# Sliding-window attention ahead of two expert layers: one merged block of probabilities a head, and a masked copy of it on GpSimd and VectorE

## The chip, the cores and the metric

The kernel runs on one core of one Trainium2 chip. The metric is the time of one execution on the device in microseconds (us), the median of several runs. The engines go by short names: PE is TensorE, DVE is VectorE, ACT is ScalarE, POOL is GpSimd, SP is SyncE, which here only issues DMAs.

## The reference

Three layers in a row over 3072 tokens. The attention comes first, over 4 batches of 768 positions with 8 heads of 64:

```python
scores = scale * np.matmul(q, k.transpose(0, 1, 3, 2))
is_sink = pos[None, :] < int(n_sink)          # n_sink = 4
rel = pos[:, None] - pos[None, :]
in_window = (rel >= 0) & (rel < int(window))  # window = 128
scores = np.where(is_sink | in_window, scores, -1000000000.0)
a = np.exp(scores - np.max(scores, axis=-1, keepdims=True))
a = a / (np.sum(a, axis=-1, keepdims=True) + 1e-09)
return np.matmul(a, v).astype(np.float32)
```

Its output, one row of 512 a token, goes through `x @ w_in` (512 to 1024), `h * softmax(h)`, a layer norm scaled with `g_ln` and `@ w_out` (1024 to 512). The third layer picks one of 8 experts for each token by `argmax(x @ w_gate)` and gives `gate * relu(x @ w1[e]) @ w2[e]`.

## The kernel before

**Tiles.** The 3072 tokens are 24 tiles of 128, six (NQ) to a batch. With a window of 128, a tile of 128 queries needs the keys of its own tile, those of the tile before it in the batch (its neighbour) and the 4 sinks. A head's scores are one block of 128x260: neighbour (0:128), sinks (128:132), own (132:260). The first tile of a batch has no neighbour; there the block is computed with other keys and masked out.

**One repetition t** of the phase that the change touches does three things beside each other: the attention of tile a = t + 1, the first layer (m1, 24 matmuls of 512 columns, and the softmax and norm behind it) of tile t, and the second matmul (m2, 48 matmuls of 260 columns) of tile t - 1. Repetition -1 has the attention of tile 0 alone, repetition 0 attention and m1. The loop is written out, so each engine has one long list in a fixed order. Numbers are split in a high and a low part for matmuls that keep fp32's precision (KH/KL, qs, xTh/xTl, LTh/LTl): ACT makes the high part, DVE or POOL the low one by subtraction.

**Attention of a tile**, in pairs of heads p = 0 to 3: PE computes the scores (`qk`, lines 1216 and 1217), DVE adds the mask and takes the maximum (`mask_scores`, line 857), ACT takes the exponential with its sum (`exps`, line 605), DVE inverts the sum (`guard` and `reciprocals`, lines 866 and 874), POOL multiplies the 260 columns of each head with the inverse (`normalise`, line 450). PE transposes neighbour and own block of both heads into one PSUM bank PT (`flip`, lines 1226 and 1227: four transposes), ACT copies the bank to `pts` (`move_pt`, line 613), and at the repetition's end PE multiplies with v (`pv`, lines 1241 and 1243), 16 matmuls, two a head. POOL's `copy_sinks` (lines 459 and 461) gathers the sinks' probabilities for `flip_sinks` and `sinks` on PE.

**PE's order** in a repetition, `iteration` below: m1 0 to 12, qk 1, m1 12 to 18, flip 0, qk 2, m1 18 to 24, rank, flip 1, qk 3, m2 0 to 18, flip 2, m2 18 to 36, flip 3, m2 36 to 48, flip_sinks, pv 0 to 3, flip_solu 0 (line 1318), sinks, flip_solu 1, qk 0 of the next tile. flip_solu reads `ubuf`, which POOL's `norm_solu` (lines 467 to 473) finishes after `copy_sinks`. Behind it POOL sends a row (line 480) and makes a low part of K (`split_low`, line 444).

**v** has two buffers; the tile's own v and the neighbour's. SP loads the next tile's v when all pv of the tile before it are done (`weighted`). DVE's `split_q_low` (line 976) makes the low part of q for a later tile, from SBUF to SBUF.

## Time and profile before

| what | value |
|---|---|
| median of 3 runs | 890.19 us (889.38 to 891.42) |
| the profiled execution's own time | 890.03 us |
| its span, first to last instruction | 888.3 us |
| mean granted clock of TensorE | 0.975 of full speed |
| PE, PE weight load | 833.9 us (94%), 710.8 us (80%) |
| DVE, ACT, POOL | 458.8 (52%), 465.8 (52%), 371.7 (42%) |
| transposes of probabilities, lines 1226 and 1227 | 16 a tile |
| granted clock, 100 to 480 us | 1.00 |

The attention phase with the first expert layer lasts until about 480 us, the rest is the third layer. Times of instructions are counted from the span's start. Matmuls are pipelined: each takes about 270 ns from its start to its end, and the distance between two starts is what it costs PE's queue. In a timeline the columns are start, duration, engine, line, operation, what it writes and reads, shapes and count, and in brackets the idle time ahead of it with what ended it.

### The profile page before, as it was taken

How to read it: one execution, taken by the hardware profiler on the slowest of the kernel's cores; microseconds unless marked ns; L12 is line 12 of the kernel's file. 1: busy time of each engine (PE TensorE's matmuls, PEld its weight loads, DVE VectorE, ACT ScalarE, POOL GpSimd, SP SyncE). 2: the span in 40 equal slices, each digit the busy share in tenths (PEclk: the TensorE clock that was granted, in tenths of full speed). 3: DMA queues.
4: the chain of work that ended last, by engine and by line, in shares of the span. 5: the costliest groups of instructions: out<-in, count | busy, mean ns of one | idle time of the engine just before them, and what ended most of it. 6: DMA issues, size and time to landing. Idle time of an engine off the chain costs nothing.

```text
span 888.3 us, 17276 instructions
## 1 busy us (share of the span) xinstructions
PE 833.9 (94%) x5349; PEld 710.8 (80%) x5350; DVE 458.8 (52%) x1553; ACT 465.8 (52%) x1063; POOL 371.7 (42%) x498
## 2 busy tenths in 40 slices
PE   3899999999999999999997479999999999999995
PEld 2679888999888999888996458888888888887884
DVE  4776677776677776776776541232321412345220
ACT  5665666665666665666654243342432633556221
POOL 5875655556655556555543403030040400307100
PEclk9899999999999999999999679999999999999998
DMA  9742343332334223433105294161251711634110
GB/s 277 208 110 62 81 112 94 86 73 73 89 98 113 74 73 73 106 88 82 26 24 202 72 339 169 40 223 47 70 195 36 233 36 42 224 111 139 47 38 21
DMA packets 39022, 95.63 MB, mean 108 GB/s; under 512 B 5677, under 2 KB 7725, under 8 KB 38960
## 3 DMA queue, kind: packets, MB, share of 16 engines
q1 hardware_dynamic: 30624, 74.62, 30.0%
q0 software_dynamic: 4160, 12.61, 3.6%
q10 hardware_dynamic: 4176, 7.63, 3.1%
q8 instruction: 31, 0.51, 0.3%
q14 instruction: 31, 0.25, 0.1%
HBM read 80.14 MB, written 15.76 MB: 108 GB/s over the span
## 4 chain that ended last, share of the span: by engine, by line
PE 80%; DVE 5%; ACT 5%; issue 3%; POOL 2%; DMA 2%; SPq 1%; ACTq 1%; POOLq 0%; DVEq 0%
PE XB L1303 15%; PE HB L1431 14%; PE HB L1277 14%; PE bank L1453 12%; PE bank L1457 6%; PE bank L1241 3%; PE bank L1441 3%; PE bank L1226 2%; PE bank L1243 2%; PE bank L1227 2%; DVE LTl L925 2%; PE HB L1318 2%; PE bank L1216 2%; PE bank L1217 2%; ACT LTh L655 2%
## 5 line engine op out<-in xcount | busy, mean ns | idle before, releaser
L450 POOL TENSOR_SCALAR prob<-prob,rinv 128x260 f32<-128x260 f32 x192 | 91.2, 487 | 173.9 <-DVE rinv L874 173.9
L562 POOL DMA_INDIRECT out<-yr,ids x28 | 28.3, 1011 | 225.6 <-issue 225.3
L605 ACT ACTIVATE prob<-prob,nmax 128x260 f32<-128x260 f32 x192 | 96.8, 507 | 42.8 <-DVE nmax L857 41.0
L1187 DVE TENSOR_TENSOR hTl<-bank,hTh 128x512 fp32r<-128x512 f32 x56 | 38.0, 689 | 152.8 <-ACT hTh L821 149.8
L539 POOL TENSOR_TENSOR WL<-est,WH 128x1024 fp32r<-128x1024 f32 x24 | 58.5, 2465 | 71.1 <-ACT WH L685 71.0
L816 ACT ACTIVATE hbuf<-HB 128x512 f32<-128x512 f32 x56 | 33.4, 596 | 85.1 <-PE HB L1431 85.1
L613 ACT COPY pts<-bank 128x512 f32<-128x512 f32 x96 | 55.9, 582 | 41.7 <-PE bank L1227 41.4
L857 DVE CUSTOM_DVE_ANT_0 prob<-bank,mask 128x260 f32<-128x260 f32 x192 | 74.6, 425 | 4.2 <-PE bank L1217 3.0
L1019 DVE TENSOR_TENSOR WL<-est,WH 128x1024 fp32r<-128x1024 f32 x40 | 50.2, 1287 | 51.4 <-ACT WH L685 51.2
L925 DVE TENSOR_TENSOR LTl<-HB,LTh 128x512 fp32r<-128x512 f32 x48 | 33.1, 689 | 84.3 <-ACT LTh L655 84.3
L685 ACT CAST WH<-est 128x1024 fp32r<-128x1024 f32 x64 | 63.2, 1046 | 21.6 <-issue 12.7
L834 ACT ACTIVATE yr<-bank,gates 128x512 f32 x28 | 19.3, 689 | 103.7 <-PE bank L1457 103.7
L1216 PE MATMUL bank<-KH,qs 128*128 128x260 f32 x192 | 57.9, 322 | 10.7 <-DVE qs L976 10.5
L1453 PE MATMUL bank<-WH,hTh 128*128 128x512 f32 x224 | 64.2, 409 | 0.0
L1431 PE MATMUL HB<-WH,x2h 128*128 128x512 f32 x224 | 62.3, 400 | 1.6 <-DVE x2l L1170 1.6
L1431 PE MATMUL HB<-WL,x2h 128*128 128x512 f32 x224 | 62.2, 400 | 0.0
L1453 PE MATMUL bank<-WL,hTh 128*128 128x512 f32 x224 | 62.0, 399 | 0.0
L1431 PE MATMUL HB<-WH,x2l 128*128 128x512 f32 x224 | 61.7, 397 | 0.0
L444 POOL TENSOR_TENSOR KL<-kraw,KH 128x1056 fp32r<-128x1056 f32 x24 | 59.2, 2466 | 4.7 <-ACT KH L592 4.1
L1303 PE MATMUL XB<-WOL,LTh 128*128 128x260 f32 x384 | 60.2, 291 | 0.0
L1303 PE MATMUL XB<-WOH,LTl 128*128 128x260 f32 x384 | 60.2, 290 | 0.0
L1277 PE MATMUL HB<-WIH,xTh 128*128 128x512 f32 x192 | 54.0, 403 | 4.3 <-DVE LTl L925 4.1
(169 smaller groups left out, 2085.2 us busy)
## 6 DMA issues: line engine op xcount, KB each, us to landing
est<-w SPq DMA_DIRECT2D x64, 512.0 KB, 5.0
kraw<-kT SPq DMA_DIRECT2D x48, 264.0 KB, 4.3
qraw<-qT SPq DMA_DIRECT2D x48, 256.0 KB, 5.0
xs<-routed ACTq DMA_DIRECT2D x29, 257.0 KB, 2.7
vt<-v SPq DMA_DIRECT2D x24, 256.0 KB, 3.1
routed<-padrow SPq DMA_DIRECT2D x8, 257.0 KB, 3.4
wst<-w_in SPq DMA_DIRECT2D x4, 512.0 KB, 6.8
wso<-w_out SPq DMA_DIRECT2D x4, 512.0 KB, 6.7
```

The costliest lines, as they stand in the source:

```text
L444: pool.tensor_tensor(KL[:, :, cols], kraw[par][:, :, :], KH[:, :, cols], ALU.subtract).then_inc(k_low, 1)
L450: pool.tensor_scalar(prob[:, h, :], prob[:, h, :], rinv[:, h:h + 1], 1.0, ALU.mult, ALU.mult).then_inc(normed, 1)
L539: pool.tensor_tensor(WL[par][:, c, :], est[c][:, :], WH[par][:, c, :], ALU.subtract).then_inc(ew_lowp, 1)
L605: act.activation(prob[:, h, :], prob[:, h, :], ACT.Exp, bias=nmax[:, h:h + 1], scale=-1.0, accum_out=esum[:, h, 0:1]).then_inc(exped, 1)
L613: act.copy(pts[:, p, :], PT[:, :]).then_inc(pt_out, 1)
L685: act.copy(WH[par][:, c, :], est[c][:, :]).then_inc(ew_high, 1)
L857: dve.tensor_tensor_reduce(out=prob[:, h, :], in0=S[h % 2][:, 0:WIN], in1=mask[:, min(i, NMASK - 1), :], scale=-SCALE, scalar=3e38, op0=AL ...
L1216: pe.matmul(S[h % 2][:, 0:WIN], qs[par][:, h, :], KH[:, h, window_of(i)], start=True, stop=False)
L1277: op = pe.matmul(HB[:, n * DM:n * DM + DM], x[:, P * c:P * c + P], w[:, c, n * DM:n * DM + DM], start=(k, c) == ("hh", 0), stop=(k, c) == ...
L1303: op = pe.matmul(XB[:, n, 0:XH], x[:, P * c:P * c + P], w[:, c, n * XH:n * XH + XH], start=(k, c) == ("hh", 0), stop=(k, c) == ("lh", FC - 1))
L1431: op = pe.matmul(HB[:, n * DM:n * DM + DM], x[:, P * c:P * c + P], w[par][:, c, n * DM:n * DM + DM], start=(k, c) == ("hh", 0), stop=(k, c ...
L1453: pe.matmul(OT[:, :], hTh[:, P * f:P * f + P], w[:, DC + f // 2, (f % 2) * DM:(f % 2) * DM + DM], start=(j == 0 and k == "hh" and c == 0), ...
```

## The change

**One block a head.** With a window of 128 the neighbour's keys k count for queries q < k and the own keys for q >= k, so the two exponentials never stand at the same place of a 128x128 block. POOL now adds the neighbour's block onto the own one (`merged`, one operation for two heads) and normalises sinks and merged block, 132 columns instead of 260. PE transposes one block a head, so a tile has 8 transposes in two flips of four instead of 16 in four.

**v by a difference.** With M the merged block transposed, the sum over own and neighbour is v_own M + (v_neighbour - v_own) (M where k > q). POOL subtracts the two tiles of v (`v_differ`) ahead of the first normalisation. A masked copy of M is made (`keep_prev`): for heads 0 to 3 by POOL from the SBUF copy, after `copy_sinks`; for heads 4 to 7 by DVE from the PSUM bank. `pts` holds the block and its masked copy for four heads each. pv has 16 matmuls as before.

**First tiles of a batch** (`lone`: 0, 6, 12, 18) compute and mask 132 columns, have no merge, no difference, no masked copy, and 8 matmuls in pv. The cleared columns ahead of K and the memsets for them go.

**Waits and order.** The second flip of a tile and the first of the next wait for `pt_prev`, where there is a masked copy, otherwise for `pt_out`. PE has no flip between m1 12 to 18 and qk 2, and none within m2 0 to 36. ACT does the exponentials of heads 4 and 5 ahead of the first copy of the bank. DVE waits with `split_q_low` for the last step of POOL's `norm_solu`. POOL makes the mask `below` once, and DVE starts after two of three masks.

The core of the diff (names: `normed` counts normalised heads, `transposed` the flips, `pt_out` ACT's copies, `pt_prev` the masked copies, `paired(a)` the tiles with a neighbour ahead of a):

```diff
         POS_STEPS = 3
         def masks_made(i):
 
-            return 4 + 4 * (i + 1) + min(i + 1, 2)
+            return 4 + sum((4, 5, 4)[:i + 1])
+
+        def lone(a):
+
+            return a % NQ == 0
+
+        def paired(a):
+
+            return a - -(-a // NQ)
 
         SINK_STEPS = 3
 
         def window_of(i):
 
-            return bass.ds(i * STEP, WIN)
+            return bass.ds(i * STEP - P, WIN) if i > 0 else bass.ds(0, STEP)
+
+        def scored(a):
+
+            return slice(P if lone(a) else 0, WIN)
 
 
...
             def normalise(a, p):
 
+                pool.wait_ge(exped, H * a + 2 * p + 2)
+                both = slice(2 * p, 2 * p + 2)
+                if not lone(a):
+                    pool.tensor_tensor(prob[:, both, P + NS:WIN], prob[:, both, P + NS:WIN], prob[:, both, 0:P], ALU.add).then_inc(merged, 1)
+                    pool.wait_ge(merged, HP * paired(a) + p + 1)
                 pool.wait_ge(inverse, HP * a + p + 1)
                 for h in (2 * p, 2 * p + 1):
-                    pool.tensor_scalar(prob[:, h, :], prob[:, h, :], rinv[:, h:h + 1], 1.0, ALU.mult, ALU.mult).then_inc(normed, 1)
+                    pool.tensor_scalar(prob[:, h, P:WIN], prob[:, h, P:WIN], rinv[:, h:h + 1], 1.0, ALU.mult, ALU.mult).then_inc(normed, 1)
+
+            def keep_prev(a, p):
+
+                if a == 1:
+                    pool.wait_ge(below_made, 2)
+                pool.wait_ge(pt_out, 2 * a + p + 1)
+                heads = lambda x: x.rearrange("k (h q) -> k h q", h=4)
+                pool.tensor_tensor(heads(pts[:, 2 * p + 1, :]), heads(pts[:, 2 * p, :]),
+                                   below[:, None, :].to_broadcast([P, 4, P]), ALU.mult).then_inc(pt_prev, 1)
+
+            def v_differ(a, par):
+
+                pool.wait_ge(v_in[par], 16 * (a // 2 + 1))
+                pool.wait_ge(weighted, HP * a)
+                pool.tensor_tensor(vt[1 - par][:, :], vt[1 - par][:, :], vt[par][:, :], ALU.subtract).then_inc(v_step, 1)
 
...
                 first = t == -1
                 second = t == 0
                 if att:
+                    if not lone(t + 1):
+                        v_differ(t + 1, 1 - par)
                     normalise(t + 1, 0)
                     if first:
                         normalise(t + 1, 1)
...
                     copy_sinks(t + 1)
+                    if not lone(t + 1):
+                        keep_prev(t + 1, 0)
                     if first:
                         split_low(t + 2, par, i)
                 if moe:
...
 
                 if a > 0:
-                    act.wait_ge(weighted, HP * (a - 1) + p + 1)
-                act.copy(pts[:, p, :], PT[:, :]).then_inc(pt_out, 1)
+                    act.wait_ge(weighted, HP * (a - 1) + 2 * p + 2)
+                act.copy(pts[:, 2 * p, :], PT[:, :]).then_inc(pt_out, 1)
 
             def move_sinks(a):
...
                 if row and moe:
                     gate(t - 2)
                 if att:
+                    exps(t + 1, 2)
                     move_pt(t + 1, 0)
-                    exps(t + 1, 2)
                     if i == 1:
                         sink_high(t + 1)
                     if t == 1:
 
                         act.wait_ge(w_prime, 1)
                         split_k_high(t + 3, 1 - par, ahead)
-                    if not first:
-                        move_pt(t + 1, 2)
+                    move_pt(t + 1, 1)
                     if second:
                         out_high(2)
-                    move_pt(t + 1, 3)
...
-                        dve.wait_ge(transposed, HP * (a - 1) + p + 1)
+                        dve.wait_ge(transposed, 2 * (a - 1) + p // 2 + 1)
                         dve.wait_ge(sink_copied, SINK_STEPS * a)
-                    dve.tensor_tensor_reduce(out=prob[:, h, :], in0=S[h % 2][:, 0:WIN],
-                                             in1=mask[:, min(i, NMASK - 1), :],
+                    dve.tensor_tensor_reduce(out=prob[:, h, scored(a)], in0=S[h % 2][:, scored(a)],
+                                             in1=mask[:, min(i, NMASK - 1), scored(a)],
                                              scale=-SCALE, scalar=3e38, op0=ALU.add, op1=ALU.min,
...
                 if a > 0:
                     dve.wait_ge(normed, H * (a - 1) + 2 * p + 2)
                 dve.reciprocal(rinv[:, cols], rden[:, cols]).then_inc(inverse, 1)
+
+            def keep_prev(a, p):
+
+                if a == 1:
+                    dve.wait_ge(below_made, 2)
+                dve.wait_ge(pt_prev, 2 * paired(a) + p)
+                dve.wait_ge(pt_out, 2 * a + p + 1)
+                heads = lambda x: x.rearrange("k (h q) -> k h q", h=4)
+                dve.tensor_tensor(heads(pts[:, 2 * p + 1, :]), heads(PT[:, :]),
+                                  below[:, None, :].to_broadcast([P, 4, P]), ALU.mult).then_inc(pt_prev, 1)
 
             def invert(a, p):
...
                 if row and moe:
                     weigh(t - 2, par)
+                if att and not lone(t + 1):
+                    keep_prev(t + 1, 1)
                 if last:
                     expert_low(0, 0, range(2, DC))
...
                     scale_out(2)
                 if att and i is not None:
+                    if moe:
+
+                        dve.wait_ge(lnp_step, LNP_STEPS * t + 4)
                     split_q_low(t + 2, par)
                 if second:
                     scale_out(3)
...
 
-                if HP * a + p > 0:
-                    pe.wait_ge(pt_out, HP * a + p)
-                for j in range(2):
-                    h = 2 * p + j
+                if lone(a if p else a - 1) and 2 * a + p > 0:
+                    pe.wait_ge(pt_out, 2 * a + p)
+                elif 2 * a + p > 0:
+                    pe.wait_ge(pt_prev, 2 * paired(a) + p)
+                for j in range(4):
+                    h = 4 * p + j
                     pe.wait_ge(normed, H * a + h + 1)
-                    pe.transpose(PT[:, 2 * j * P:2 * j * P + P], prob[:, h, 0:P], ident[:, :])
-                    op = pe.transpose(PT[:, (2 * j + 1) * P:(2 * j + 2) * P], prob[:, h, P + NS:WIN], ident[:, :])
+                    op = pe.transpose(PT[:, j * P:j * P + P], prob[:, h, P + NS:WIN], ident[:, :])
                 op.then_inc(transposed, 1)
 
             def pv(a, p, par):
 
-                pe.wait_ge(pt_out, HP * a + p + 1)
+                if lone(a):
+                    pe.wait_ge(pt_out, 2 * a + p // 2 + 1)
+                else:
+                    pe.wait_ge(pt_prev, 2 * paired(a) + p // 2 + 1)
                 if p == 0:
-                    pe.wait_ge(v_in[par], 16 * (a // 2 + 1))
+                    if lone(a):
+                        pe.wait_ge(v_in[par], 16 * (a // 2 + 1))
+                    else:
+                        pe.wait_ge(v_step, paired(a) + 1)
                     if a > 0:
 
                         pe.wait_ge(xT_low, a)
                 for j in range(2):
                     h = 2 * p + j
                     dst = OT[D * j:D * j + D, P * p:P * p + P]
-                    pe.matmul(dst, vt[1 - par][:, h * D:h * D + D], pts[:, p, 2 * j * P:2 * j * P + P],
-                              start=(p == 0), stop=False, skip_group_check=True)
-                    op = pe.matmul(dst, vt[par][:, h * D:h * D + D], pts[:, p, (2 * j + 1) * P:(2 * j + 2) * P],
-                                   start=False, stop=False, skip_group_check=True)
+                    cols = slice((h % 4) * P, (h % 4) * P + P)
+                    if not lone(a):
+                        pe.matmul(dst, vt[1 - par][:, h * D:h * D + D], pts[:, 2 * (p // 2) + 1, cols],
+                                  start=(p == 0), stop=False, skip_group_check=True)
+                    op = pe.matmul(dst, vt[par][:, h * D:h * D + D], pts[:, 2 * (p // 2), cols],
+                                   start=(p == 0 and lone(a)), stop=False, skip_group_check=True)
                 op.then_inc(weighted, 1)
 
...
                 if att:
-                    flip(a, 0)
                     qk(a, 2, par, i)
                 if moe:
                 if att:
-                    flip(a, 1)
+                    flip(a, 0)
                     qk(a, 3, par, i)
                 if second:
                     wprime(1)
-                if x2:
-                    m2(t - 1, 0, 18)
-                if att:
-                    flip(a, 2)
-                if second:
                     wprime(2)
                 if x2:
-                    m2(t - 1, 18, 36)
-                if att:
-                    flip(a, 3)
+                    m2(t - 1, 0, 36)
+                if att:
+                    flip(a, 1)
                 if second:
                     wprime(3)
```

Three places show what this makes of the order. First PE in a steady repetition, from the last m2 matmuls ahead of the old last flip to the first pv matmul; `bank<-ident,prob` is a transpose of probabilities. Before:

```order
L1303 MATMUL XB<-WOL,LTh 128x260 x4
L1226 MATMUL bank<-ident,prob 128x128 [waits normed,pt_out]
L1227 MATMUL bank<-ident,prob 128x128
L1226 MATMUL bank<-ident,prob 128x128 [waits normed]
L1227 MATMUL bank<-ident,prob 128x128
L1303 MATMUL XB<-WOL,LTh 128x260 x4
L1303 MATMUL XB<-WOH,LTl 128x260 x8
L1250 MATMUL bank<-ident,sinkp 128x128 [waits masked,sink_copied]
L1241 MATMUL bank<-pts,vt 64x128 [waits xT_low,v_in1,pt_out]
```

The same place of the changed kernel, which has no flip between this one and the one ahead of qk 3:

```order
L1367 MATMUL XB<-WOL,LTh 128x260 x4
L1283 MATMUL bank<-ident,prob 128x128 [waits normed,pt_prev]
L1283 MATMUL bank<-ident,prob 128x128 [waits normed] x3
L1367 MATMUL XB<-WOL,LTh 128x260 x4
L1367 MATMUL XB<-WOH,LTl 128x260 x8
L1314 MATMUL bank<-ident,sinkp 128x128 [waits masked,sink_copied]
L1305 MATMUL bank<-pts,vt 64x128 [waits xT_low,v_step,pt_prev]
```

The flip stands at the same place, 36 m2 matmuls behind the first m2; it now has four heads, and its second wait is for a masked copy instead of ACT's copy. On POOL, the end of a tile's attention in a steady repetition, before (`prob` are the probabilities, `sinkp` the gathered sinks, `ubuf` what flip_solu reads):

```order
L450 TENSOR_SCALAR prob<-prob,rinv 128x260 [waits inverse]
L450 TENSOR_SCALAR prob<-prob,rinv 128x260
L459 CAST sinkp<-prob 128x32 [waits normed,sink_T]
L459 CAST sinkp<-prob 128x32
L461 TENSOR_TENSOR sinkp<-prob,sinkp 128x32 [waits sink_copied]
L467 TENSOR_TENSOR pw<-lnst,half 128x1 [waits ln_step]
```

and in the changed kernel:

```order
L474 TENSOR_TENSOR prob<-prob 128x2x128 [waits exped]
L478 TENSOR_SCALAR prob<-prob,rinv 128x132 [waits inverse,merged]
L478 TENSOR_SCALAR prob<-prob,rinv 128x132
L502 CAST sinkp<-prob 128x32 [waits normed,sink_T]
L502 CAST sinkp<-prob 128x32
L504 TENSOR_TENSOR sinkp<-prob,sinkp 128x32 [waits sink_copied]
L486 TENSOR_TENSOR pts<-pts,below 128x512 [waits pt_out]
L510 TENSOR_TENSOR pw<-lnst,half 128x1 [waits ln_step]
```

A merge has come ahead of each pair of normalisations and the masked copy between the sinks and `norm_solu`. On DVE, the low part of q has another wait; its row in the changed kernel's steady repetition is

```order
L1029 TENSOR_TENSOR qs<-qraw,qs 64x1024 [waits q_high,lnp_step]
```

where `lnp_step` is POOL's count of the steps of `norm_solu`; it waited for `q_high` alone.

## Rows read from the trace of the kernel before

**Rows 1.** The page, part 1: busy us and share of the span.
```profile
PE 833.9 (94%) x5349; PEld 710.8 (80%) x5350; DVE 458.8 (52%) x1553; ACT 465.8 (52%) x1063; POOL 371.7 (42%) x498
```

**Rows 2.** The page, part 4: the chain that ended last, shares by engine.
```profile
PE 80%; DVE 5%; ACT 5%; issue 3%; POOL 2%; DMA 2%; SPq 1%; ACTq 1%; POOLq 0%; DVEq 0%
```

**Rows 3.** Busy us in windows: PE, PEld, DVE, ACT, POOL; clock, DMA share, GB/s.
```profile
40.00:44.00 4.00, 3.85 (x19) 1.50 (x19) 3.47 (x12) 3.87 (x11) 4.00 (x4) 1.00 0.27 92
200.00:300.00 100.00, 99.20 (x816) 89.90 (x815) 68.29 (x273) 63.76 (x175) 59.43 (x91) 1.00 0.34 83
```

**Rows 4.** The timeline of PE, repetition from 319.63.
```profile
319.63 1.17 PE L1277 MATMUL HB<-WIH,xTh 128*128 128x512 f32 x4 [0.16 <-DVE LTl L925]
...
324.30 0.27 PE L1226 MATMUL bank<-ident,prob 128*128 128x128 f32 x1
324.41 0.27 PE L1227 MATMUL bank<-ident,prob 128*128 128x128 f32 x1
...
326.68 0.31 PE L1226 MATMUL bank<-ident,prob 128*128 128x128 f32 x1
...
332.39 0.27 PE L1226 MATMUL bank<-ident,prob 128*128 128x128 f32 x1
...
334.47 0.45 PE L1241 MATMUL bank<-pts,vt 128*64 128x128 f32 x4
...
336.42 0.66 PE L1318 MATMUL HB<-ident,ubuf 128*128 128x128 f32 x4
...
338.57 1.16 PE L1277 MATMUL HB<-WIH,xTh 128*128 128x512 f32 x4 [0.16 <-DVE LTl L925]
```

**Rows 5.** The timelines of ACT and DVE in the same repetition.
```profile
324.65 0.19 ACT L605 ACTIVATION_READ_ACCUMULATOR prob<-prob,nmax 128x1 f32 x1
...
326.81 0.69 DVE L890 TENSOR_REDUCE lnst<-HB 128x1 f32<-128x512 f32 x1 [0.82 <-PE HB L1277]
...
327.83 0.70 ACT L647 ACTIVATE ebuf<-HB,lnst 128x512 f32<-128x512 f32 x1
...
330.07 0.20 ACT L605 ACTIVATION_READ_ACCUMULATOR prob<-prob,nmax 128x1 f32 x1
```

**Rows 6.** The timeline of POOL in the same repetition.
```profile
330.89 0.95 POOL L450 TENSOR_SCALAR prob<-prob,rinv 128x260 f32<-128x260 f32 x2 [1.90 <-DVE rinv L874]
...
332.30 0.25 POOL L461 TENSOR_TENSOR sinkp<-prob,sinkp 128x32 f32<-128x32 f32 x1
...
334.39 1.52 POOL L473 TENSOR_SCALAR ubuf<-ubuf,pw 128x512 f32<-128x512 f32 x2
```

**Rows 7.** POOL by line, mean ns after the comma; line 469: ns min/median/max.
```profile
L444 POOL TENSOR_TENSOR KL<-kraw,KH 128x1056 fp32r<-128x1056 f32 x18 | 44.5, 2472 | 0.6
L473 POOL TENSOR_SCALAR ubuf<-ubuf,pw 128x512 f32<-128x512 f32 x42 | 31.9, 767 | 2.2
...
L469 POOL TENSOR_SCALAR pw<-lnst,pw x24: 267/945/1865, 48.2 to 484.4; 128x1 f32<-128x1 f32 x24
```

**Rows 8.** The loads of v from 100 to 480 us: issue to landing.
```profile
DMA to landing us min/median/max: 2.7/3.2/3.5
```

**Rows 9.** Timelines of PE, POOL, DVE and ACT at the start.
```profile
24.86 0.70 PE L1241 MATMUL bank<-pts,vt 128*64 128x128 f32 x4
...
29.87 1.15 PE L1277 MATMUL HB<-WIH,xTh 128*128 128x512 f32 x4 [0.23 <-ACT xTh L636]
...
52.11 1.17 PE L1277 MATMUL HB<-WIH,xTh 128*128 128x512 f32 x4 [0.15 <-DVE LTl L925]
...
48.56 1.86 POOL L473 TENSOR_SCALAR ubuf<-ubuf,pw 128x512 f32<-128x512 f32 x2
...
46.22 1.22 DVE L976 TENSOR_TENSOR qs<-qraw,qs 64x1024 fp32r<-64x1024 f32 x1
...
48.30 0.89 DVE L994 TENSOR_SCALAR wso<-wso,gcol 128x512 f32<-128x512 f32 x2 [0.86 <-DMA wso<-w_out]
...
49.22 1.05 ACT L679 CAST WOH<-wso 128x1024 fp32r<-128x1024 f32 x1 [0.83 <-DVE wso L994]
```

63 lines of the change are left out of this document (33 added, 30 removed).

## The prediction

> **What bounds the kernel now.** I read the page first. TensorE (PE) is busy 94% of the span [rows 1] and the chain that ended last lies on it for 80% [rows 2], so a saving counts only if PE's own queue gets shorter and nothing new holds it. The stretches say where: in the attention phase PE is busy 99.20 us of 100, GpSimd (POOL) 59.43, at a granted clock of 1.00 [rows 3]. POOL has time to spare on average; the question is when it is done with each thing.
>
> So I took one repetition of the loop, t with its tile a = t+1, in PE's timeline. It starts with the first m1 matmul at 319.63 and the next starts at 338.57: a period of 18.94 us, of which PE waits 0.16 [rows 4]. A transpose takes a slot of 0.11 us there (324.30 to 324.41), a flip of four 0.44. The 16 matmuls of pv with the one transpose ahead lie between 334.47 and 336.42, some 0.12 each [rows 4]. There is no hole into which a late result could fall: what reaches PE late is paid in full, in each repetition.
>
> **PE's queue in the change.** Eight of 16 transposes of a tile go: the old first and third flip, 2 x 0.44 = 0.87 us. The tiles without a neighbour (0, 6, 12, 18) also lose 8 pv matmuls, 8 x 0.12 = 0.97. Their score matmuls shrink from 260 to 132 columns; I count nothing for that, because the 128-column transposes and pv matmuls already have slots of 0.11 to 0.12, so the slot seems to be set by something else than the columns. Bounds: nothing, or half of 16 x 0.12 a tile, 1 us, in four tiles.
>
> **What the second flip now waits for.** The order of PE shows the second flip of four transposes waiting for `normed` and `pt_prev`, 36 m2 matmuls behind the first. On POOL, `pt_prev` of this tile is the masked copy of heads 0 to 3 (`keep_prev(a, 0)`), which stands behind the last merge, the last two normalisations and the three copies of the sinks. I follow that chain, with times of the repetition at 319.63.
>
> PE has no flip ahead of the last m1 matmuls any more, so they end 0.44 earlier. DVE takes the row maximum from 326.81 on and ACT's exponential starts at 327.83 [rows 5]; now some 0.41 earlier (ACT must first copy the first flip, which ends about 327.4). ACT's last exponential of the tile, its accumulator read out, ended at 330.07 + 0.20 = 330.27 [rows 5]; now 329.86. From there on POOL:
> - merge of heads 6 and 7, 128x256: no such row exists. POOL's two-input operation takes 2.472 us at 1056 columns [rows 7] and 0.25 at 32 [rows 6], so 0.25 + 2.17 ns x (columns - 32): 0.74 us. It ends at 330.64. DVE's reciprocals are ready by then.
> - a wait on its own result (0.12) and two normalisations of 132 columns. At 260 the pair takes 0.95 [rows 6], at 512 one takes 0.767 [rows 7]; so 1.16 ns a column, 0.33 each: 331.42.
> - the sink copies, 0.71 from the end of the normalisation (330.89 + 0.95) to 332.55 [rows 6]: 332.13.
> - `keep_prev`, 128x512 with two inputs: 0.25 + 480 x 2.17 ns = 1.29, with issue 0.1: 333.5; PE sees it at about 333.6.
>
> PE itself is ready for that flip at 332.39 - 0.87 = 331.52 [rows 4]. It stands for 2.1 us, and everything behind it (12 m2 matmuls, the sinks, pv, the turning of ubuf, the next scores) comes 333.6 - 332.39 = **1.2 us later than before**. The 0.87 is gone and 1.2 more: the 36 m2 matmuls cover only part of the longer chain. Bounds of this term: if two-input work on POOL cost what its one-input work does (0.767 at 512, 0.47 at 256), the merge saves 0.27 and the copy 0.52 and 0.4 remains; if it ran at 2.34 ns a column (2.472/1056) on top of 0.25, it is 1.5. I take 1.2, since both shapes are the very kind of operation of the 1056-column row.
>
> The page "GPSIMD Engine Reference" of the Trainium skill, section 3.1, has 4497 ns for a two-input add of 2048 columns, 2.2 ns a column all told. By that, as an estimate, the merge would be 0.56, the copy 1.12 and the term 0.9, and the total some 6 us less than by the rows. Its section 4.1 advises VectorE for two-input work, against this change; the row at 1056 columns agrees in rate (2.34 ns a column).
>
> **What follows is covered.** The first flip needs heads 2 and 3: ACT reads out the second exponential until 324.65 + 0.19 = 324.84 [rows 5], merge to 325.6, normalisations to 326.4; PE wants the first head at 326.68 - 0.44 = 326.24 and the last 0.33 later [rows 4]. A tie, counted at nothing, and the later wait would swallow a few tenths of it anyway. The subtraction `v_differ` (1.29) waits for v: its load is issued when pv is done and lands 3.2 us later (2.7 to 3.5) [rows 8], about when POOL is through with its 2.47 us split of K. It delays the first normalisation by nearly 1 us, but that one has 4 us until the first flip. DVE's copy of heads 4 to 7 follows ACT's copy of the bank at about 334.9 and takes 0.7 like other PSUM operations of 512 columns; pv of those heads begins at 336.7. Norm_solu starts 0.8 us later than before, but its reader comes 1.2 later, and its small operation no longer meets DVE's split of q: 945 ns in the median, 267 at the least [rows 7]. If PE did not wait at the flip, norm_solu would be next: it ended its first half at 334.39 + 0.76 = 335.15 for a reader at 336.42 [rows 4, 6].
>
> **Tiles without a neighbour** have no merge and no copy, and their second flip waits for `pt_out`. PE is 0.87 + 0.97 earlier; norm_solu's first half, at about 334.1, just meets its reader at 334.6. I count -1.7 for each of tiles 6, 12 and 18.
>
> **The start.** Tile 0 has pv at 24.86 and m1 begins at 29.87 [rows 9]; with half of pv, shorter exponentials and one flip less on the chain about -1.4 (bounds 0 and -2.5). In the repetition t = 0 POOL is full (4.00 of 4.00 us [rows 3]) and ended norm_solu at 48.56 + 1.86 = 50.42 [rows 9]. It gets three merges with their waits (+2.6), shorter normalisations (-0.9), the copy (+1.3), and about -1.1 from sink copies that no longer run beside the split of q: 52.3. DVE's new wait then puts behind it, in series, the split of q 1.22, the scaling of w_out 0.89, ACT's copy of that 1.05 [rows 9], and the move and subtraction of LT, 0.6 and 0.7: the next m1 at 56.8 instead of 52.11, with the earlier start 55.4. So +3.3 in all (bounds 0 and +6). This is the one place where the wait on `lnp_step` costs; in the steady loop the split of q ends 1.4 us ahead of the LT subtraction.
>
> **Sum**, against the profiled execution (890.03 us, 0.16 under the median of 890.19): start +3.3; 19 tiles with a neighbour from tile 2 on x 1.2 = +22.8; three without x -1.7 = -5.1. 890.0 + 21.0 = **911 us**. The expert phase is untouched.
>
> **The rivals.**
> - Cheap GpSimd (0.10): two-input operations at the one-input price; 19 x 0.4 = 7.6, so 896. For it: strides and the bf16 mask are new. Against: 1056, 1024 and 32 columns lie on one line.
> - Dearer (0.09): the wait in each tile, and the starved t = 0, bring the granted clock down for a while, or v lands late beside K and Q loads and pushes both flips. At 1.5 a tile and +6 at the start 890 + 28.5 + 6 - 5 = 919.5; with a us or two of half clock 922. Against: clock 1.00 even where PE had a few tenths free [rows 3].
> - Not slower (0.09): POOL's chain ends before PE has done its 36 m2 matmuls, so that the transposes are a saving. It decides at 332.39: if `keep_prev` ends before that, a tile is not longer; by 331.5 all of the 0.87 is kept and the sum is 890 + 3.3 - 16.5 - 5.1 = 872. The chain would have to be 2.1 us shorter, more than the copy itself; only a reading mistake of mine about what the flip waits for, or a much cheaper POOL, does that.
> - The same within 0.2% (0.02): 0.1 a tile.
> My forecast has the remaining 0.70, with a range of its own from 902 to 919.
>
> **How the numbers follow.** 0.2%, 1.8 us, is about what a measurement of this kernel can tell from no change. Slower: 0.70 + 0.10 + 0.09 = 0.89; same 0.02; faster 0.09. The range that leaves out the faster case and the far end of the dear one is 896 to 921.
>
> **What would show it.** Right: in the profile after, PE idles about 2 us in each repetition ahead of the second flip, released by POOL's masked copy; the period is about 20.1 us, and 17 in the repetitions of tiles 6, 12, 18; the merge takes 0.74, the copy 1.29. Wrong: no such wait, or a wait of PE at ubuf or at the first flip instead; a merge under 0.5; tile 1's repetition no longer than before.

## The result

The changed kernel takes 914.41 us (median of 4 runs, 913.01 to 916.19) against 890.81 (889.38 to 891.56) for the kernel before in the same measurement: ratio 1.027, 95% interval 1.0253 to 1.0287. It is slower, by 23.6 us; I had forecast 911, from 896 to 921. The profiled execution took 916.19 us, 26.2 above that of before, and has a span of 914.5. It is the longest of the four runs, so what is divided up below is 26.2 us and not 23.6.

The page's part 1 (busy us, share, instructions), to set against [rows 1]:

```profile
PE 820.3 (90%) x5093; PEld 690.9 (76%) x5094; DVE 473.1 (52%) x1570; ACT 439.2 (48%) x1015; POOL 459.1 (50%) x619
```

PE is busy 13.6 us less, and POOL 87.4 us more, with 121 instructions more. PE has less to do, and yet the span is longer, so it waits more. Part 4, the chain that ended last by engine, against [rows 2]:

```profile
PE 66%; ACT 9%; POOL 9%; issue 6%; DVE 6%; SPq 1%; DMA 1%; ACTq 1%; POOLq 0%; DVEq 0%
```

PE fell from 80% to 66% of it and POOL rose from 2% to 9%. Windows (PE, PEld, DVE, ACT, POOL busy; granted clock, DMA share, GB/s), one in the steady loop against [rows 3], the rest at the start:

```profile
44.00:48.00 4.00, 0.00 (x0) 0.00 (x0) 1.70 (x5) 0.07 (x1) 3.77 (x8) 1.00 0.35 129
48.00:52.00 4.00, 3.60 (x11) 1.58 (x12) 1.70 (x4) 0.80 (x2) 2.65 (x5) 0.57 0.03 10
60.00:64.00 4.00, 4.00 (x22) 3.08 (x22) 0.64 (x4) 1.28 (x3) 3.90 (x5) 0.77 0.00 0
76.00:80.00 4.00, 4.00 (x33) 3.68 (x34) 2.98 (x2) 0.85 (x2) 3.90 (x4) 0.64 0.00 0
200.00:300.00 100.00, 91.98 (x712) 81.59 (x711) 70.66 (x280) 57.75 (x165) 74.86 (x110) 1.00 0.36 87
```

In the loop PE is busy 91.98 of 100 us instead of 99.20 and the clock is full; at the start it is not, where the kernel before had 1.00 from 30 to 73 us. Who it waits for stands in the waits from 100 to 500 us (engine, what, releaser: us in total, times, longest):

```profile
PEld bank L1283 <- POOL pts L486: 32.0, 17, 1.9
PE bank L1283 <- POOL pts L486: 28.5, 17, 1.7
```

17 times, once in each repetition whose tile has a neighbour, PE stands 28.5/17 = 1.68 us at a flip until POOL's masked copy (line 486) is there. In one repetition the timeline of PE reads, to set against [rows 4]:

```profile
103.04 1.16 PE L1341 MATMUL HB<-WIH,xTh 128*128 128x512 f32 x4 [0.15 <-DVE LTl L978]
...
109.66 0.75 PE L1283 MATMUL bank<-ident,prob 128*128 128x128 f32 x4
...
116.87 0.66 PE L1283 MATMUL bank<-ident,prob 128*128 128x128 f32 x4 [1.66 <-POOL pts L486]
...
123.11 1.16 PE L1341 MATMUL HB<-WIH,xTh 128*128 128x512 f32 x4 [0.16 <-DVE LTl L978]
```

The period is 20.07 us (18.94 before). The first flip shows no wait in this row, the second shows 1.66. On POOL, to set against [rows 6]:

```profile
113.44 0.73 POOL L474 TENSOR_TENSOR prob<-prob 128x256 f32<-128x256 f32 x1 [1.48 <-ACT prob L653]
114.27 0.72 POOL L478 TENSOR_SCALAR prob<-prob,rinv 128x132 f32<-128x132 f32 x2
115.13 0.36 POOL L502 CAST sinkp<-prob 128x32 fp32r<-128x32 f32 x2
115.46 0.25 POOL L504 TENSOR_TENSOR sinkp<-prob,sinkp 128x32 f32<-128x32 f32 x1
115.67 1.15 POOL L486 TENSOR_TENSOR pts<-pts,below 128x512 f32<-128x512 f32 x1
```

This is the chain of the forecast: last merge, two normalisations, sinks, copy. The copy ends at 116.82 and the flip starts at 116.87.

**Where the 26.2 us are.** The starts of the first m1 matmul, read off PE's timelines, divide the run:

| stretch | before | after | difference | forecast |
|---|---|---|---|---|
| until m1 of t = 0 | 29.87 | 27.35 | -2.5 | -1.4 |
| t = 0 | 22.24 | 31.03 | +8.8 | +4.7 |
| t = 1 | 20.77 | 24.63 | +3.9 | +1.2 |
| t = 2 to 22 (21 periods) | 398.51 | 414.28 | +15.8 | +16.5 |
| from m1 of t = 23 to the end of the span | 416.9 | 417.2 | +0.3 | 0 |

The border between the first two rows is that of one execution. The kernels of the experiments below do the same work up to m1 of t = 0, and it begins between 26.15 and 28.15 us in their traces. When it begins late, the second row tends to be shorter by part of it, so the two are best read as a sum: +6.3, with +3.3 forecast.

The loop came as forecast: 18 repetitions with a neighbour grew by 1.1 each (1.2 forecast), the three without shrank from 19.15 to 17.80. The first two repetitions cost 12.7 where I had 5.9. At the end of t = 0, DVE and PE:

```profile
50.27 0.69 DVE L926 TENSOR_TENSOR pts<-bank,below 128x512 f32<-128x512 f32 x1 [4.54 <-ACT pts L661]
50.87 0.87 DVE L1047 TENSOR_SCALAR wso<-wso,gcol 128x512 f32<-128x512 f32 x2
51.78 1.22 DVE L1029 TENSOR_TENSOR qs<-qraw,qs 64x1024 fp32r<-64x1024 f32 x1
53.03 2.92 DVE L1047 TENSOR_SCALAR wso<-wso,gcol 128x512 f32<-128x512 f32 x2
...
57.55 0.69 DVE L978 TENSOR_TENSOR LTl<-HB,LTh 128x512 fp32r<-128x512 f32 x1 [0.29 <-ACT LTh L703]
```

```profile
48.40 1.12 PE L1283 MATMUL bank<-ident,prob 128*128 128x128 f32 x4 [5.14 <-POOL pts L486]
49.45 2.94 PE L1391 MATMUL XB<-parked,wg 128*8 128x256 f32 x8
...
58.38 2.02 PE L1341 MATMUL HB<-WIH,xTh 128*128 128x512 f32 x4 [1.86 <-DVE LTl L978]
```

and POOL beside them:

```profile
49.34 1.51 POOL L516 TENSOR_SCALAR ubuf<-ubuf,pw 128x512 f32<-128x512 f32 x2
52.91 2.36 POOL L529 TENSOR_TENSOR WOL<-wso,WOH 128x1024 fp32r<-128x1024 f32 x1 [2.05 <-ACT WOH L727]
```

norm_solu ended at 50.85; I had 52.3 less the earlier start of 1.4, which is the same, but by luck. POOL stands still twice early in t = 0, for the load of v (0.60) and for ACT's KH (1.91), so the earlier m1 doesn't reach it in full. It is without a pause only from its split of K on, in the kernel before and then in the changed one:

```profile
35.63 2.45 POOL L444 TENSOR_TENSOR KL<-kraw,KH 128x1056 fp32r<-128x1056 f32 x1 [1.41 <-ACT KH L592]
```

```profile
34.91 2.43 POOL L467 TENSOR_TENSOR KL<-kraw,KH 128x1056 fp32r<-128x1056 f32 x1 [1.91 <-ACT KH L640]
```

That is 0.72 earlier and not 1.4, and from there to the end of norm_solu POOL takes 15.94 for 14.79, 1.15 more and not the 1.9 of my sum. The two misses cancel. What I had not counted at all comes behind norm_solu. DVE's split of q did not start there but at 51.78: the scaling of w_out ahead of it in DVE's list (`scale_out(2)`, line 1047) had stood behind the masked copy of heads 4 to 7 (line 926), which now waits for the late second flip. That is 0.9. The next scaling took 2.92 instead of the 0.89 of [rows 9], because it met POOL's subtraction of line 529: 2.0 more. Together 3.0, and the repetition ended at 58.38 instead of the 55.4 forecast.

### The profile page after: what moved, and what is told of

The parts are those of the page before. It is cut to its first block, busy times and chain, and to the rows that moved or that the text cites. A ratio compares the mean times of both kernels' runs of the same rounds, so it can differ in the third digit from the quotient of the medians.

```text
span 914.5 us, 16918 instructions
## 1 busy us (share of the span) xinstructions
PE 820.3 (90%) x5093; PEld 690.9 (76%) x5094; DVE 473.1 (52%) x1570; ACT 439.2 (48%) x1015; POOL 459.1 (50%) x619
## 4 chain that ended last, share of the span: by engine, by line
PE 66%; ACT 9%; POOL 9%; issue 6%; DVE 6%; SPq 1%; DMA 1%; ACTq 1%; POOLq 0%; DVEq 0%
PE HB L1488 14%; PE HB L1341 13%; PE bank L1510 11%; PE XB L1367 6%; PE bank L1514 6%; PE bank L1283 3%; ACT prob L653 3%; PE bank L1498 3%; POOL pts L486 2%; ACT ebuf L695 2%; PE bank L1305 2%; PE bank L1307 2%; POOL prob L478 2%; POOL prob L474 2%; PE HB L1382 2%
## 5 line engine op out<-in xcount | busy, mean ns | idle before, releaser
L653 ACT ACTIVATE prob<-prob,nmax 128x260 f32<-128x260 f32 (+1 forms) x192 | 93.4, 489 | 59.0 <-DVE nmax L900 59.0
L478 POOL TENSOR_SCALAR prob<-prob,rinv 128x132 f32<-128x132 f32 x192 | 69.8, 376 | 40.0 <-DVE rinv L917 32.1
L474 POOL TENSOR_TENSOR prob<-prob 128x256 f32<-128x256 f32 x80 | 58.8, 735 | 57.8 <-ACT prob L653 57.6
L900 DVE CUSTOM_DVE_ANT_0 prob<-bank,mask 128x260 f32<-128x260 f32 (+1 forms) x192 | 70.4, 402 | 6.9 <-PE bank L1272 4.0
L733 ACT CAST WH<-est 128x1024 fp32r<-128x1024 f32 x64 | 63.4, 1046 | 21.2 <-issue 12.7
L1283 PE MATMUL bank<-ident,prob 128*128 128x128 f32 x192 | 36.3, 301 | 41.0 <-POOL pts L486 37.2
L1271 PE MATMUL bank<-KH,qs 128*128 128x260 f32 (+1 forms) x192 | 55.0, 307 | 12.2 <-POOL mask L415 10.7
L661 ACT COPY pts<-bank 128x512 f32<-128x512 f32 x48 | 28.1, 586 | 78.6 <-PE bank L1283 76.5
```

The lines of the kernel that those rows point to most:

```text
L474: pool.tensor_tensor(prob[:, both, P + NS:WIN], prob[:, both, P + NS:WIN], prob[:, both, 0:P], ALU.add).then_inc(merged, 1)
L478: pool.tensor_scalar(prob[:, h, P:WIN], prob[:, h, P:WIN], rinv[:, h:h + 1], 1.0, ALU.mult, ALU.mult).then_inc(normed, 1)
L653: act.activation(prob[:, h, scored(a)], prob[:, h, scored(a)], ACT.Exp, bias=nmax[:, h:h + 1], scale=-1.0, accum_out=esum[:, h, 0:1]).then ...
L733: act.copy(WH[par][:, c, :], est[c][:, :]).then_inc(ew_high, 1)
L900: dve.tensor_tensor_reduce(out=prob[:, h, scored(a)], in0=S[h % 2][:, scored(a)], in1=mask[:, min(i, NMASK - 1), scored(a)], scale=-SCALE, ...
L1283: op = pe.transpose(PT[:, j * P:j * P + P], prob[:, h, P + NS:WIN], ident[:, :])
```

## The experiments

Two theories for the whole: (A) the second flip's wait for the masked copy is what costs; the saving of the transposes is there and returns without the wait. (B) The changed wait of DVE on `lnp_step`, or the fuller POOL, costs as such. For the start there are three more: DVE's operations stand in series, DVE and POOL hold each other up, or PE's clock is low. Each was timed against the kernel before on the same chip.

**1. The flip waits for ACT's copy only.** The second flip overwrites the bank, which ACT has copied; POOL's masked copy reads `pts` in SBUF, which the flip doesn't touch. Only the next tile's first flip overwrites what DVE's masked copy reads.

```diff
-                if lone(a if p else a - 1) and 2 * a + p > 0:
+                if p or (lone(a - 1) and a > 0):
                     pe.wait_ge(pt_out, 2 * a + p)
                 elif 2 * a + p > 0:
                     pe.wait_ge(pt_prev, 2 * paired(a) + p)
```

> The second flip of a tile waits for ACT's copy of the bank (pt_out) instead of POOL's masked copy; nothing else changes, and no work is left out. Theory (the 1.7 us in which PE stands ahead of the second flip are the wait for a copy that the flip does not read): POOL's last normalisation of the tile ends 0.2 us before PE comes to the flip, so the wait is gone, the period falls from 20.0 to about 18.1 us, and 19 tiles x 1.9 give 914 - 36 = 878, with something more at the start: 872 to 880, faster than the kernel before. Rival (POOL's whole chain of merges and normalisations is too long, so that the wait only changes its name to normed): period 19.5 or more, 900 to 914. Second rival (PE gets to the turning of ubuf too early and waits there for norm_solu, which is still behind the masked copy): period 18.6 to 19, 885 to 895.

Measured 887.00 us (884.76 to 888.68, 9 runs), ratio 0.9962 (0.9948 to 0.9976), 27 us under the changed kernel but 7 above the 880 that I expected at most. The period is 18.48. The waits from 100 to 500 us have no line of PE for POOL's `pts` any more. This is theory A. Without the 0.87 of the transposes the period of 18.94 would be 18.07; the 0.41 that are left over show at the repetition's end, on DVE:

```profile
282.73 1.22 DVE L1029 TENSOR_TENSOR qs<-qraw,qs 64x1024 fp32r<-64x1024 f32 x1 [1.82 <-POOL ubuf L516]
```

DVE stands 1.82 us for norm_solu, and the scores of the next tile start at 284.05, behind this split.

**2. The copy ahead of the last normalisation.** POOL's `keep_prev(a, 0)` moves from behind the sinks to behind the third normalisation; the flip's wait stays.

```diff
+                    if not lone(t + 1):
+                        keep_prev(t + 1, 0)
                     normalise(t + 1, 3)
                     copy_sinks(t + 1)
-                    if not lone(t + 1):
-                        keep_prev(t + 1, 0)
```

> POOL makes the masked copy of heads 0 to 3 ahead of the last merge and normalisation of the tile, in the 1.48 us in which it stands idle there; the flip's wait stays as it is. No work is left out. Theory (it is the copy's place behind the sinks that makes it late, not its price): the copy lies in POOL's idle time, the second flip waits for nothing, period about 18.1, and 872 to 880. Norm_solu is earlier by the copy's 1.15 us too. Rival (POOL's load itself is the bound): the copy pushes the last merge back by most of its 1.15 us and the period stays above 19.5, 900 or more.

Measured 887.07 us (886.08 to 887.55, 6 runs), ratio 0.9961 (0.9948 to 0.9973). The wait is met in time and the saving is back, without a change of any instruction: it was the copy's place that cost, not POOL's load. Here too I had expected 880 at most. On POOL, a repetition near 308 us:

```profile
308.78 1.17 POOL L486 TENSOR_TENSOR pts<-pts,below 128x512 f32<-128x512 f32 x1
311.94 0.72 POOL L478 TENSOR_SCALAR prob<-prob,rinv 128x132 f32<-128x132 f32 x2 [0.89 <-DVE rinv L917]
```

Now the inverse of the last heads comes 0.89 late. In every second repetition it is so; the periods alternate between 18.44 and 18.60.

**3. DVE's wait on `lnp_step` alone.**

```diff
-                    if moe:
-
-                        dve.wait_ge(lnp_step, LNP_STEPS * t + 4)
                     split_q_low(t + 2, par)
```

> DVE's new wait for norm_solu ahead of the low part of q is taken out; all else as in the changed kernel, no work left out. Theory (the wait costs some 4 us or more at the start, where the scaling of w_out and the next LT stand behind it, and moves the collision of the two engines in the steady loop from POOL's small operation to the sending of the row): repetition 0 shorter by 2 to 5 us. In the steady loop DVE reaches the split of q while POOL makes the sink copies and the masked copy, both ahead of the second flip: if the two engines stop each other there, the masked copy ends up to 1.2 us later in each of 19 tiles, and in sum 912 + 10 to 20. If they do not, 909 to 912. Either way the steady part tells whether the wait is worth having in this kernel; a rival says that it does nothing but delay, then 909 or less.

Measured 914.22 us (913.38 to 915.59, 4 runs), ratio 1.026 (1.024 to 1.0281): the changed kernel's time. t = 0 takes 31.02 us, t = 1 24.58. So theory B falls for this wait, and so does what I forecast of it, that it costs at the start: without it the same operations stand in series behind the late flip.

**4. The same taken out of the kernel of experiment 1** (both edits together).

> The second flip waits for pt_out and DVE never waits for norm_solu. All work is done. The run with pt_out alone has a period of 18.48 us, of which about 0.4 seems to be PE waiting for the low part of q, since the split starts only when norm_solu is done. Theory (an SBUF-only two-input operation of DVE and POOL's operations exclude each other, whoever comes second waits): without the wait the split meets POOL's small operation and pushes ubuf by about 1.2, so that PE waits 0.6 to 0.8 at the turning of ubuf instead of 0.4 for q: period 18.6 to 18.9, and with 3 us less at the start 886 to 892. Rival (the wait only delays): period 18.1, 876 to 879.

Measured 888.24 us (885.71 to 888.93, 9 runs), ratio 0.9975 (0.9961 to 0.9989). The start gains (t = 1 takes 21.64 instead of 23.57), but the loop loses, because the split of q now runs into norm_solu. POOL, DVE and PE of one repetition:

```profile
297.74 2.38 POOL L516 TENSOR_SCALAR ubuf<-ubuf,pw 128x512 f32<-128x512 f32 x2
```

```profile
297.50 1.22 DVE L1029 TENSOR_TENSOR qs<-qraw,qs 64x1024 fp32r<-64x1024 f32 x1
```

```profile
299.42 0.66 PE L1379 MATMUL HB<-ident,ubuf 128*128 128x128 f32 x4 [0.35 <-POOL ubuf L516]
```

norm_solu takes 2.38 instead of 1.51 and PE waits for it. So the wait neither costs nor gives anything in the total of the changed kernel, and is worth having in the loop once the flip is on time.

**5. Experiment 1 with the wait only for t > 1.**

```diff
-                    if moe:
+                    if moe and t > 1:
```

> The second flip waits for pt_out as in the first run of this set, and DVE's wait for norm_solu is left out in the repetitions 0 and 1 only. No work is left out. Theory (the two causes are apart and add up: the flip's wait in every tile, the serial chain behind DVE's wait at the start): the first run's time less 3 to 5 us, 868 to 876. Rival (once the flip no longer waits, POOL's out_low and the loads of w_out set the start, so that DVE's wait is hidden there): the same as the first run within 1 us.

Measured 883.75 us (882.66 to 884.54, 4 runs), ratio 0.992 (0.9898 to 0.9942). t = 1 and t = 2 fall to 22.16 and 18.30 (23.57 and 19.88 with the wait), t = 0 stays at 30.7.

**6. The scaling of w_out's third pair ahead of DVE's masked copy**, in the changed kernel and in that of experiment 5.

```diff
+                if second:
+                    scale_out(2)
                 if att and not lone(t + 1):
                     keep_prev(t + 1, 1)
                 ...
-                if second:
-                    scale_out(2)
```

> The changed kernel with one line of DVE's order moved: the third scaling of w_out (scale_out(2), repetition 0 only) stands ahead of the masked copy of heads 4 to 7, as in time it did before the change (45.11 us), not behind it (50.87 us in the changed kernel's trace). All work is done. Theory (repetition 0 is 31.0 us long instead of 22.2 because the scalings of w_out wait behind that copy, which waits for PE's second flip, and then meet POOL's two-input work on the port that DVE and POOL share, 2.9 us instead of 0.9): scale_out(2) runs at about 45, the next ones follow sooner; repetition 0 becomes 3 to 5 us shorter, the whole 909 to 912. Rival (the start is long because of PE's wait at the second flip and the lower clock behind it; the scalings are ready in time anyway): within 1 us of the changed kernel.

Measured 912.84 us (910.46 to 913.50, 4 runs), ratio 1.0255 (1.0236 to 1.0274). t = 0 takes 30.78, where I had expected 3 to 5 us less than 31.03. The scaling no longer stands between the masked copy and the split of q, but it now runs beside POOL's last normalisation of the tile, which takes 1.07 (from 46.21) for 0.72, and m1 began 0.31 later. So the flip and the masked copy are 0.75 later on the clock of the trace (51.02 for 50.27), the split starts at 51.74 for 51.78, and the next scaling still takes 2.86 beside line 529. t = 1 falls from 24.63 to 22.48; the reason is read below.

> The second flip waits for pt_out, DVE does not wait for norm_solu in repetitions 0 and 1, and scale_out(2) is moved ahead as in the run before this one. All work is done. Theory: the same 3 to 5 us at the start on top of the fourth run's 883.8, so 879 to 881. Rival: 883 to 884.

Measured 881.19 us (880.50 to 882.90, 4 runs), ratio 0.9912 (0.9894 to 0.9929). t = 0 takes 28.68 and t = 1 20.63, for 30.70 and 22.16 in experiment 5.

**7. The copy of heads 0 to 3 on DVE**, from PSUM, ahead of `solu`, and none on POOL; the flip waits for it as in the change.

```diff
                     copy_sinks(t + 1)
-                    if not lone(t + 1):
-                        keep_prev(t + 1, 0)
...
+                if att and not lone(t + 1):
+                    keep_prev(t + 1, 0)
                 if moe:
                     solu(t, att)
```

> The masked copy of heads 0 to 3 is made by DVE from the PSUM bank, ahead of its products for the layer norm, instead of by POOL from SBUF; the flip's wait on it stays. All work is done. Theory (what costs is that the copy stands last in POOL's queue; DVE has a hole of its own): DVE takes 0.7 us for it some 3 us ahead of the second flip, POOL's norm_solu is ready 1.15 us sooner minus the 0.65 us by which DVE's statistics are late, DVE's split of q no longer comes too late; period 18.1 to 18.3, and 877 to 882, under the 887 of the run that only changed the flip's wait. Rival (DVE's later sums and inverses push POOL's last normalisation and with it the flip): period 18.6 to 19, 887 to 896.

Measured 880.83 us (880.14 to 881.78, 4 runs), ratio 0.9905 (0.9889 to 0.9922). On DVE and then PE, one repetition:

```profile
308.20 0.68 DVE L924 TENSOR_TENSOR pts<-bank,below 128x512 f32<-128x512 f32 x1
```

```profile
311.09 0.60 PE L1283 MATMUL bank<-ident,prob 128*128 128x128 f32 x4
```

The copy takes 0.68 on DVE for 1.15 on POOL and ends 2.2 us ahead of the flip, which doesn't wait. Periods are 18.22 and 18.44 in turn, t = 0 takes 29.23.

**8. Only tile 1's copy on DVE**, in the changed kernel.

```diff
-                    if not lone(t + 1):
+                    if not lone(t + 1) and t != 0:
                         keep_prev(t + 1, 0)
...
+                if att and second:
+                    keep_prev(t + 1, 0)
```

> The changed kernel, with the copy of heads 0 to 3 of tile 1 alone made by DVE from PSUM; all other tiles as changed. If the second flip's wait for GpSimd is what makes repetition 0 long, it falls from 31.0 to about 29.2 us, as in the kernel where DVE makes all these copies, and the total from 914.4 to about 912.5. If the flip is late in repetition 0 for the merges and normalisations ahead of the copy, or what follows it (scaling of w_out against GpSimd's out_low) decides, repetition 0 stays within 0.5 us of 31.0 and the total at 914.

Measured 912.46 us (910.86 to 915.32, 5 runs), ratio 1.0262 (1.0241 to 1.0284). The kernel before had 888.56 in this measurement, and the interval of the ratio overlaps that of the changed kernel (1.0253 to 1.0287), so the totals don't part the two; the traces do, with t = 0 at 29.35 against 31.03. PE:

```profile
45.95 0.80 PE L1285 MATMUL bank<-ident,prob 128*128 128x128 f32 x2 [2.60 <-POOL prob L478]
46.68 3.40 PE L1393 MATMUL XB<-parked,wg 128*8 128x256 f32 x8
```

The flip starts 2.4 earlier, yet waits 2.60 for the normalisations, and the scaling of line 1047 is as long as ever (2.87, from 51.16). The copy is 1.7 of the 8.8 us of t = 0.

**9. Experiment 7 with the eased start**: the edits of 5 and 6 added to it.

> The kernel with the copy of heads 0 to 3 on DVE (880.8 us), and two edits that act in repetitions 0 and 1 alone: the scaling of w_out's third pair of chunks moves ahead of DVE's copy of heads 4 to 7, and DVE's wait on lnp_step is left out for t = 0 and 1. If the start of the changed kernel is long because these stand in series, as the runs with and without them say (repetition 0 from 30.7 to 28.7 us, repetition 1 from 22.2 to 20.6 on top of the late flip), the same edits give 875 to 878 us here, repetition 0 at 27.5 and repetition 1 at 20.5 us. If the start is bound by PE's clock or by GpSimd, 880 to 881 as without them.

Measured 879.09 us (878.39 to 881.24, 6 runs), ratio 0.9895 (0.9876 to 0.9914). I had expected 875 to 878. t = 1 falls from 22.52 to 20.04, as expected; t = 0 does not fall to 27.5 (it takes 29.82), as its last scaling takes 3.39 beside line 529. It is the fastest version, 9.5 us under the kernel before; from experiment 7, at 0.9905, its interval doesn't part it.

**10. Experiment 9 with the last scaling behind LT**, ACT's copy of it likewise.

```diff
-                if second:
-                    scale_out(3)
                 ...
                 if att:
                     x_low(t + 1)
+                if second:
+                    scale_out(3)
```

> The kernel with the copy on DVE and the eased start, and the scaling of w_out's last pair of chunks moved behind the move and subtraction of LT on DVE, its copy by ACT likewise. In the changed kernel this scaling takes 2.9 us beside GpSimd's out_low where it takes 0.89 in the kernel before, and LT and the next m1 stand behind it. If that is on the path, repetition 0 is 2 to 3 us shorter than without this edit. If GpSimd's out_low and its split of K then come later and hold repetition 1, as much comes back there and the total is the same within 1 us.

Measured 882.17 us (881.10 to 883.30, 6 runs), ratio 0.9925 (0.9907 to 0.9944), 3 us above experiment 9. t = 0 gains 1.5 (28.35; I had expected 2 to 3), so the scaling was on its path, but t = 1 pays 5.1 (25.16), more than the gain that I had expected it to give back. In it PE has this row:

```profile
65.91 0.83 PE L1282 MATMUL bank<-ident,prob 128*128 128x128 f32 x2 [3.20 <-POOL prob L478]
```

POOL's last subtraction of w_out comes later (57.15 for 54.80), and its list for tile 2 behind it. Behind the idle time the clock is 0.50 from 66 to 70 us, so not all of the 5.1 is POOL's list.

**11. PE kept busy in t = 0.** The changed kernel, with two of PE's small products repeated ahead of the second flip, where PE stands anyway.

```diff
                 if second:
                     wprime(1)
                     wprime(2)
+                    wprime(1)
+                    wprime(2)
```

> The changed kernel, in which PE does two of its four small products of w_gate and w_out a second time in repetition 0 (16 matmuls, 3.6 us, same result in the same place), where it otherwise stands 5.1 us for GpSimd's masked copy. Nothing else changes and the flip cannot start later than GpSimd lets it, so this is more work for PE and none on the path. If PE's granted clock after that idle time is what costs at the start (0.57 from 48 to 52 us, 0.86 over repetition 1), the clock is at or near 1.00 there, the flip and the eight matmuls behind it take 0.66 and 1.9 us instead of 1.12 and 2.94, repetition 1 falls from 24.6 to about 22.5 us as in the one run in which it had clock 1.00, and the total from 914.4 to about 911.5. If the series of DVE's operations and the wait for the copy are all of it, the repetitions stay at 31.0 and 24.6 us and the total at 914. The clock may also fall behind the second idle time, 1.9 us ahead of repetition 1; then repetition 1 stays at 24.6 with a clock of 0.86.

Measured 914.42 us (912.25 to 916.52, 5 runs), ratio 1.0264 (1.0244 to 1.0285): the same. PE's timeline:

```profile
48.42 0.66 PE L1283 MATMUL bank<-ident,prob 128*128 128x128 f32 x4 [1.70 <-POOL pts L486]
49.00 1.89 PE L1391 MATMUL XB<-parked,wg 128*8 128x256 f32 x8
...
58.19 2.04 PE L1341 MATMUL HB<-WIH,xTh 128*128 128x512 f32 x4 [3.16 <-DVE LTl L978]
```

and its windows:

```profile
48.00:52.00 4.00, 3.58 (x29) 2.11 (x30) 2.14 (x4) 1.01 (x2) 2.67 (x5) 1.00 0.03 13
...
56.00:60.00 4.00, 1.81 (x4) 1.49 (x5) 3.61 (x9) 3.27 (x8) 3.09 (x2) 0.68 0.28 68
60.00:64.00 4.00, 4.00 (x17) 2.74 (x15) 0.32 (x2) 1.08 (x3) 3.90 (x5) 0.50 0.01 4
```

The clock is now 1.00 behind the flip, and the eight matmuls take 1.89 for 2.94; yet from the flip to the next m1 it is 9.8 us, as against 10.0. PE is through sooner and stands 3.16 for LT instead of 1.86. t = 0 takes 31.96, but only as its first m1 began early, at 26.23: the flip (48.42) and the next m1 (58.19) are where they were. So in t = 0 the slow clock costs next to nothing; DVE's series sets the end. Behind that second idle time the clock falls all the same, and t = 1 takes 24.76. That is the third case of the expectation.

## Why the prediction was right, and where it missed

**The sign and the mechanism** were as forecast: PE's queue is shorter, the second flip waits for POOL's masked copy in every repetition with a neighbour, and all behind it moves. Experiments 1, 2 and 7 take the wait away in three ways (a wait less, an earlier place, another engine) and each brings the total from 914 to between 880.8 and 887.1. That it is this wait is shown.

**The term of 1.2 us a tile** measured 1.1 (20.05 on average for 18.95). Its parts erred against each other. The merge takes 0.735 (forecast 0.74), the copy 1.15 (1.29), a normalisation 0.375 (0.33), sinks 0.71 in both. PE stands 1.66 instead of 2.1; the profile counts this from the end of the matmul ahead, so in PE's queue, from start to start, it is about 1.8. The first flip, the tie that I counted at nothing, takes 0.39 or 0.40 to the next scores in 12 of the 20 repetitions from 100 to 500 us, as before, and 0.48 to 0.69 in the other 8. The repetitions without a neighbour are 17.80, not 17.2: the kernel before takes 19.15 there and not the 18.94 that I started from, and PE idles 0.31 us ahead of the next scores, which together is nearly all of it.

The linear price between 32 and 1056 columns of [rows 6, 7] was good for the merge and high for the copy. `v_differ`, of the same 512 columns and all fp32, took 1.297 in the mean and fits it; the copy differs from it in that its second input is bf16 and repeated for each head, and no run parts these two. The page "GPSIMD Engine Reference" of the Trainium skill, section 3.1, leads by its rate to 1.12 for 512 columns, as an estimate; the copy's row agrees, the merge's row (0.735 for 0.56) does not.

**The step that missed is the start**: +3.3 forecast for everything until m1 of t = 1, and 1.2 for t = 1; measured +6.3 and +3.9. I followed POOL's list to the end of norm_solu, with two errors that cancelled, and then took DVE's operations at the durations and in the order of before. Two things were wrong there. `scale_out(2)`, which in the kernel before had run at 45.11, ahead of the split of q, stands behind DVE's masked copy of heads 4 to 7, and so behind the late flip: the 0.9 by which the split of q starts late. Moving it (experiment 6) doesn't give the 0.9 back, as it then holds up POOL. And the later DVE work runs beside other POOL work: `scale_out(3)` beside `out_low(2)`, 2.92 for 0.89. Experiment 8 gives 1.7 of t = 0 to the copy, experiment 10 1.5 to this scaling, and experiment 11 nothing to the clock.

For t = 1 there were two suspects. One is again a collision, of DVE's split of q with POOL's split of K:

```profile
77.71 3.44 DVE L1029 TENSOR_TENSOR qs<-qraw,qs 64x1024 fp32r<-64x1024 f32 x1
```

It takes 3.44 us for 1.22; POOL's row began at 77.64 and took 2.43. The other is the clock, over the whole of t = 1. Here is the changed kernel, and then the one of experiment 6 with the scaling alone moved:

```profile
58.38:83.01 24.63, 22.18 (x149) 19.11 (x150) 16.44 (x51) 11.39 (x30) 16.93 (x24) 0.86 0.23 54
```

```profile
58.44:80.92 22.48, 19.27 (x149) 16.59 (x150) 16.88 (x51) 11.52 (x30) 16.79 (x24) 1.00 0.34 87
```

In the second the split takes 3.45, as long as in the first, and t = 1 is 2.15 us shorter with a clock of 1.00; PE is busy 2.9 us less with the same instructions. One can see it matmul by matmul. The repetition begins with the 12 m1 matmuls, which take 4.53 us in the changed kernel (58.38 to 62.91, its first row is shown above) and 2.92 in the other (58.44 to 61.36):

```profile
58.44 1.17 PE L1341 MATMUL HB<-WIH,xTh 128*128 128x512 f32 x4 [0.16 <-DVE LTl L978]
```

The second flip with the 12 m2 matmuls behind it takes 3.33 for 1.95. That is 3.0 in all; PE's waits within the repetition are some 0.9 shorter in the changed kernel, which leaves the 2.1. In experiment 3 the split takes 1.30 and t = 1 is as long as ever (24.58), with a clock of 0.86. So while the flip is late it is the clock that makes up about 2.1 of the +3.9, not this collision. All four kernels with PE idle for 1.8 to 3.2 us right ahead of m1 and a late flip (the changed one, experiments 3, 8 and 11) have 0.86 to 0.88 and 24.6 to 24.8 us; that of experiment 6 stood 0.16 there. The kernels with the flip on time fit: with 2.3 to 4.0 us of idle time ahead of m1 the clock over t = 1 is 0.90 to 0.93 (experiments 1, 4, 5 and 7), with 1.5 or less it is 1.00 (experiments 2 and 9 and the second kernel of 6). Experiment 10 stood only 0.16 there and has 0.86, but it has the idle time of 3.20 within t = 1. What the low clock costs is read from rows; that the idle time brings it is an agreement over these traces, as I did not set the clock by itself. In the loop, where PE stands 1.66 us once in a repetition, it stays at 1.00. The collision does cost in experiment 1, where the scores wait 2.45 us for q; there experiment 5 gets 1.4 back.

I had named a lower clock at the start under the dearer rival, as a thing of a starved t = 0. It came, and its price was paid in t = 1. The page "TensorE: Matmul & The Clock Gate" of the Trainium skill, Part 1, has a clock that is one of 1.2 and 2.4 GHz by how busy the engine has been; the 0.50 and 1.00 of experiment 11's windows agree.

**The wait on `lnp_step`** I charged with the start, and experiment 3 shows that it costs nothing in the changed kernel: norm_solu ended at 50.85 and DVE comes to the split of q only at 51.78, behind the late flip. With the flip on time it costs 3 us in t = 1 and 2 (experiment 5) and saves some 0.2 a repetition in the loop: (888.24 - 883.75)/20, from experiments 4 and 5; their 21 periods from t = 2 on take 390.76 and 385.68 us in the traces, which says the same.

**The rival "not slower"** I held at 0.09 since the chain would have to be 2.1 us shorter. I had looked for a cheaper POOL; what makes it come true is that the wait was not needed, or that the copy can stand elsewhere in the order.

## What to carry to other kernels

Ask of each wait which buffer it protects: the second flip waited for a copy whose input it doesn't overwrite, and this turned a saving of 0.4% (experiment 1) into a loss of 2.7%. Where a result must be early, its place in the engine's list can count for more than its cost (experiment 2). In the first repetitions, where work comes once only, work out again what runs beside what: an operation that comes some us later meets other neighbours, and here took three times as long.
